# Rows folded with their mirror rows before a sequence transform, with the tokens reordered

## What was changed

Token s and token 576 - s share their cosine and have opposite sines. The change adds and subtracts these rows before the transform, so that it runs over 289 rows in three tiles (64, 128 and 97) and no longer over 576 in five. For that GpSimd folds columns over all tiles into `fold_mid`, five DMAs of SyncE's queue bring the upper rows onto their mirror partitions in `fold_rev`, and GpSimd then folds rows and the second column level. The queries are taken in an order in which tokens from 289 on are reversed within their blocks of 64, and the host puts the output back in order; the copies out of the banks become three instructions where they were two. The last pair's out rows are placed behind the first L1132 block. At the start, the loads of heads 2 and 3 and of the first two values are placed behind the copies of heads 0 and 1.

```diff
+FT = 3
...
+def fold_rows(t):
+    return (HD, P, HALF - HD - P)[t]
+
+
+def token_order():
+
+
+    order = np.arange(S)
+    for c in range(4, S // HD):
+        a = max(HD * c, HALF)
+        order[a:HD * c + HD] = order[a:HD * c + HD][::-1].copy()
+    return order
...
-    seq = np.zeros((2, P, NT, HALF), np.float32)
-    for t in range(NT):
-        rows, a = tile_rows(t), tile_start(t)
+    seq = np.zeros((2, P, FT, HALF), np.float32)
+    for t in range(FT):
+        rows, a = fold_rows(t), tile_start(t)
...
-        x_att = sb("x_att", [P, PAIRS, NT, P], stack=early)
+        x_att = sb("x_att", [P, PAIRS, FT, P], stack=early)
+        fold_mid = sb("fold_mid", [P, PPB, NT, P], stack=early)
+        fold_rev = sb("fold_rev", [P, PPB, FT, P], stack=early)
...
-                dve.wait_ge(folded, FOLD_STEPS * (b - 1))
+                dve.wait_ge(folded, FOLD_STEPS * (b - 2) + FOLD_LEVEL)
...
-        FOLD_PARTS = (NT + 1) // 2
-        FOLD_STEPS = 4 * FOLD_PARTS + 2
+        FOLD_LEVEL = 8
+        FOLD_STEPS = FOLD_LEVEL + 7
+        FOLD_SLOTS = 7
         FOLD_FROM = 13
+        REVERSE_DMAS = 5
         XF_DMAS = [16 * n for n in (9, 14, 23, 28)]
 
+
+        UPPER = HD * 5
+
+        def upper_blocks(a):
+            return a.rearrange("p (c i) -> p c i", i=HD)
...
+                def reverse(b):
+                    if b == 0:
+                        sp.wait_ge(cleared, 1)
+                    sp.wait_ge(folded, FOLD_STEPS * b + FOLD_LEVEL)
+                    for dst, src in ((fold_rev[1:HD + 1, :, 0:2, :], fold_mid[0:HD, :, 3:5, :]),
+                                     (fold_rev[0:1, :, 0:2, :], fold_mid[P - 1:P, :, 3:5, :]),
+                                     (fold_rev[HD + 1:P, :, 1, :], fold_mid[HD:P - 1, :, 3, :]),
+                                     (fold_rev[HD + 1:fold_rows(2) - 1, :, 0, :], fold_mid[fold_rows(2):P, :, 2, :]),
+                                     (fold_rev[1:HD, :, 2, :], fold_mid[HD:P - 1, :, 4, :])):
+                        sp.dma_start(dst, src).then_inc(reversed_in, 16)
+
                 load_head(0)
                 load_head(1)
-                load_head(2)
-                load_values(0)
-                load_head(3)
-                load_values(1)
                 for u in range(UNITS):
                     copy_high(u)
+                    if u == 0:
+                        load_values(0)
+                        load_head(2)
+                    if u == 1:
+                        load_head(3)
+                        load_values(1)
...
+                    b, n = divmod(u - FOLD_FROM, 2 * PPB)
+                    if b >= 0 and n == 2:
+                        reverse(b)
...
                 flatten(B - 2)
                 flatten(B - 1)
+                reverse(B - 1)
...
                 def fold(b, n):
                     q = PPB * b
-                    if n == 2 * FOLD_PARTS:
-                        low, high = x_raw[:, b % 2, 0:2, :, 0], x_raw[:, b % 2, 2:4, :, 0]
-                        nc.gpsimd.tensor_tensor(x_att[:, q + 1:q + 3, :, 0], low, high, ALU.subtract
-                                                ).then_inc(folded, 1)
-                        nc.gpsimd.tensor_tensor(x_att[:, q:q + 4:3, :, 0], low, high, ALU.add).then_inc(folded, 1)
-                        return
-                    part, level = divmod(n, 2)
-                    tiles = slice(2 * part, min(2 * part + 2, NT))
-                    mid = fold_mid[:, :, 0:tiles.stop - tiles.start, :]
+                    x = x_raw[:, b % 2, :, :, :]
+                    att = x_att[:, q:q + PPB, :, :]
+                    lower = fold_mid[:, :, 0:FT, :]
+                    upper = fold_rev[:, :, ::-1, :]
                     if n == 0:
                         pool.wait_ge(norm_done, PPB * (b + 1))
-                    if b or n:
-                        pool.wait_ge(folded, FOLD_STEPS * b + 2 * n)
-                    if level == 0:
-                        low, high = x_raw[:, b % 2, 0:2, tiles, 1:P], x_raw[:, b % 2, 3:1:-1, tiles, P - 1:0:-1]
-                        sums, differences = mid[:, 0:2, :, 1:P], mid[:, 2:4, :, 1:P]
+                        nc.gpsimd.tensor_tensor(fold_mid[:, 0:4:3, :, 0], x[:, 0:2, :, 0], x[:, 2:4, :, 0], ALU.add
+                                                ).then_inc(folded, 1)
+                        nc.gpsimd.tensor_tensor(fold_mid[:, 1:3, :, 0], x[:, 0:2, :, 0], x[:, 2:4, :, 0], ALU.subtract
+                                                ).then_inc(folded, 1)
+                    if n < 3:
+                        tiles = (slice(3, 5), slice(1, 3), slice(0, 1))[n]
+                        low, high = x[:, 0:2, tiles, 1:P], x[:, 3:1:-1, tiles, P - 1:0:-1]
+                        nc.gpsimd.tensor_tensor(fold_mid[:, 2:4, tiles, 1:P], low, high, ALU.subtract
+                                                ).then_inc(folded, 1)
+                        nc.gpsimd.tensor_tensor(fold_mid[:, 0:2, tiles, 1:P], low, high, ALU.add).then_inc(folded, 1)
+                    elif n == 3:
+                        pool.wait_ge(reversed_in, 16 * REVERSE_DMAS * (b + 1))
+                        for a, c, op in ((0, 2, ALU.add), (2, 3, ALU.subtract), (3, 4, ALU.add)):
+                            nc.gpsimd.tensor_tensor(att[:, a:c, :, 0], lower[:, a:c, :, 0], upper[:, a:c, :, 0], op
+                                                    ).then_inc(folded, 1)
+                        nc.gpsimd.tensor_tensor(lower[:, 0:2, :, 1:P], lower[:, 0:2, :, 1:P], upper[:, 0:2, :, 1:P],
+                                                ALU.add).then_inc(folded, 1)
+                    elif n == 4:
+                        nc.gpsimd.tensor_tensor(lower[:, 2:4, :, 1:P], lower[:, 2:4, :, 1:P], upper[:, 2:4, :, 1:P],
+                                                ALU.subtract).then_inc(folded, 1)
+                        pool.wait_ge(folded, FOLD_STEPS * (b + 1) - 2)
                     else:
-                        low, high = mid[:, 0:4:2, :, 1:P], mid[:, 1:4:2, :, P - 1:0:-1]
-                        sums, differences = x_att[:, q:q + 4:2, tiles, 1:P], x_att[:, q + 1:q + 4:2, tiles, 1:P]
-                    nc.gpsimd.tensor_tensor(differences, low, high, ALU.subtract).then_inc(folded, 1)
-                    nc.gpsimd.tensor_tensor(sums, low, high, ALU.add).then_inc(folded, 1)
+                        low, high = lower[:, 0:4:2, :, 1:P], lower[:, 1:4:2, :, P - 1:0:-1]
+                        if n == 5:
+                            nc.gpsimd.tensor_tensor(att[:, 0:4:2, :, 1:P], low, high, ALU.add).then_inc(folded, 1)
+                        else:
+                            nc.gpsimd.tensor_tensor(att[:, 1:4:2, :, 1:P], low, high, ALU.subtract
+                                                    ).then_inc(folded, 1)
+                            pool.wait_ge(folded, FOLD_STEPS * (b + 1))
+                    if n == 2:
+                        pool.wait_ge(folded, FOLD_STEPS * b + FOLD_LEVEL)
 
                 for u in range(UNITS):
                     split(u)
                     b, n = divmod(u - FOLD_FROM, 2 * PPB)
-                    if b >= 0 and n <= 2 * FOLD_PARTS:
+                    if b >= 0 and n < FOLD_SLOTS:
                         fold(b, n)
-                        pool.wait_ge(folded, FOLD_STEPS * b + 2 * n + 2)
-                for n in range(UNITS - FOLD_FROM - 2 * PPB * (B - 2), 2 * FOLD_PARTS + 1):
+                for n in range(UNITS - FOLD_FROM - 2 * PPB * (B - 2), FOLD_SLOTS):
                     fold(B - 2, n)
-                for n in range(2 * FOLD_PARTS + 1):
+                for n in range(FOLD_SLOTS):
...
-                            nc.scalar.activation(y_even[:, m, S * b + HALF:S * b + S], src[:, HALF - 2:0:-1],
-                                                 ACT.Copy).then_inc(ev_even, 1)
+                            nc.scalar.activation(y_even[:, m, S * b + HALF:S * b + UPPER], src[:, S - UPPER + 1:HALF - 1],
+                                                 ACT.Copy)
+                            nc.scalar.activation(upper_blocks(y_even[:, m, S * b + UPPER:S * b + S]),
+                                                 upper_blocks(src[:, 1:S - UPPER + 1])[:, ::-1, :], ACT.Copy
+                                                 ).then_inc(ev_even, 1)
...
+                nc.vector.memset(fold_rev[:, :, :, :], 0.0)
...
                     for b in range(2):
-                        nc.vector.tensor_scalar(y_nyq[:, S * b:S * b + HALF], psum[6 + g][0:2, 0:HALF],
+                        src = psum[6 + g][0:2, :]
+                        nc.vector.tensor_scalar(y_nyq[:, S * b:S * b + HALF], src[:, 0:HALF],
                                                 batch_sel[:, b:b + 1], None, ALU.mult)
-                        m = nc.vector.tensor_scalar(y_nyq[:, S * b + HALF:S * b + S], psum[6 + g][0:2, HALF - 2:0:-1],
+                        nc.vector.tensor_scalar(y_nyq[:, S * b + HALF:S * b + UPPER], src[:, S - UPPER + 1:HALF - 1],
```

(44 more changed lines are left out.)

## The program it belongs to

```python
def _attn_ref(q, k, v):                 # (4, 8, 576, 64) each
    scores = scale * np.matmul(q, k.transpose(0, 1, 3, 2))
    mask = block_i >= block_j           # blocks of 64 tokens
    ...
    return np.matmul(attn, v).astype(np.float32)

def _moe_ref(x, w_ch1, w_ch2):          # x (4, 576, 512), w (512, 2048), (2048, 512)
    X = np.fft.fft(x, axis=1)
    X = np.fft.fft(X, axis=2)
    u = x + np.real(X).astype(np.float32)
    ...
    ch = np.maximum(un @ w_ch1, 0.0) @ w_ch2
    return (u + ch).astype(np.float32)

def _moe2_ref(x, U, V, w_ch1, w_ch2):   # U (576, 32), V (32, 576)
    u = x + (x.transpose(0, 2, 1) @ U @ V).transpose(0, 2, 1)
    ch = np.maximum(u @ w_ch1, 0.0) @ w_ch2
    return (u + ch).astype(np.float32)
```

## The kernel as it stood

| | before |
|---|---|
| time, median of 3 | 1114.34 us |
| profiled execution: its own time | 1114.33 us |
| profiled execution: span | 1112.4 us |
| TensorE matmul busy | 1089.9 us (98%) |
| GpSimd busy | 669.0 us (60%) |
| ScalarE busy | 489.9 us (44%) |
| VectorE busy | 393.1 us (35%) |
| granted TensorE clock, mean | 1.0 |
| chain that ended last, TensorE's share | 96% |
| attention, from the first matmul to the first transform | 14.57 to 190.67 us |
| transforms over tokens and columns begin, `g` = 0 | 190.67, 215.82 us |

### Its profile

One profiled execution on the slowest core, in us unless ns is written; L12 is line 12 of the kernel. 1 busy time (PEld: TensorE's weight loads), 2 busy tenths in 40 slices (PEclk: granted clock), 3 DMA queues, 4 the chain that ended last, 5 costly groups with the idle time before them and its releaser, 6 DMA issues.

```text
span 1112.4 us, 17722 instructions
## 1 busy us (share of the span) xinstructions
PE 1089.9 (98%) x6100; PEld 948.8 (85%) x6100; DVE 393.1 (35%) x778; ACT 489.9 (44%) x1078; POOL 669.0 (60%) x597
## 2 busy tenths in 40 slices
PE   4999999999999999999999999999999999999998
PEld 3888887668999999899998996899999999999897
DVE  5898995345323222232232114233112121121211
ACT  5777775123443444344433433344434434444432
POOL 6578985433666666566665662465655665566564
PEclk9999999999999999999999999999999999999999
DMA  9769876801000000000000431000000000000000
GB/s 268 206 206 233 224 181 158 275 17 48 1 1 1 1 1 1 1 0 0 0 0 0 133 126 45 1 1 29 1 1 29 1 29 0 0 28 0 29 1 29
DMA packets 34219, 64.01 MB, mean 58 GB/s; under 512 B 3494, under 2 KB 12712, under 8 KB 34152
## 3 DMA queue, kind: packets, MB, share of 16 engines
q1 hardware_dynamic: 34072, 62.84, 19.8%
q10 hardware_dynamic: 80, 0.29, 0.1%
HBM read 44.25 MB, written 4.72 MB: 44 GB/s over the span
## 4 chain that ended last, share of the span: by engine, by line
PE 96%; DMA 2%; DVE 1%; SPq 1%; issue 0%; POOL 0%; ACT 0%; DVEq 0%; POOLq 0%
PE banks_ps L501 36%; PE banks_ps L515 36%; PE banks_ps L269 5%; PE banks_ps L400 4%; PE banks_ps L1144 4%; PE banks_ps L349 3%; PE banks_ps L1163 2%; PE banks_ps L639 2%; PE banks_ps L530 1%; DMA q_mask<-q_pair 1%; PE banks_ps L343 1%; PE banks_ps L1166 1%; PE banks_ps L421 1%; SPq L699 1%; PE banks_ps L1132 0%; DMA raw<-kq 0%
## 5 line engine op out<-in xcount | busy, mean ns | idle before, releaser
L555 POOL TENSOR_TENSOR w_lo<-w_raw,w_hi 128x512 fp32r<-128x512 f32 x192 | 248.8, 1296 | 266.5 <-ACT w_hi L551 266.5
L586 DVE SCALAR_TENSOR_TENSOR h_lo<-banks_ps,h_hi 128x384 fp32r<-128x384 f32 x192 | 107.0, 557 | 545.3 <-ACT h_hi L582 545.3
L564 POOL TENSOR_TENSOR w_lo<-w_raw,w_hi 128x512 fp32r<-128x512 f32 x192 | 247.4, 1289 | 42.5 <-ACT w_hi L560 41.2
L501 PE MATMUL banks_ps<-inT_hi,w_hi 128*128 128x384 f32 x768 | 260.6, 339 | 0.0
L501 PE MATMUL banks_ps<-inT_hi,w_lo 128*128 128x384 f32 x768 | 258.7, 337 | 0.0
L501 PE MATMUL banks_ps<-inT_lo,w_hi 128*128 128x384 f32 x768 | 257.8, 336 | 0.0
L515 PE MATMUL banks_ps<-w_hi,h_lo 128*128 128x512 f32 x576 | 227.8, 396 | 0.0
L515 PE MATMUL banks_ps<-w_lo,h_hi 128*128 128x512 f32 x576 | 227.4, 395 | 0.0
L515 PE MATMUL banks_ps<-w_hi,h_hi 128*128 128x512 f32 x576 | 224.9, 390 | 0.0
L582 ACT ACTIVATE h_hi<-banks_ps 128x384 fp32r<-128x384 f32 x192 | 94.5, 492 | 265.2 <-PE banks_ps L501 265.2
L560 ACT ACTIVATE w_hi<-w_raw 128x512 fp32r<-128x512 f32 x192 | 121.0, 630 | 155.5 <-PE banks_ps L515 155.5
(11 more groups left out here) (98 smaller groups left out, 1104.4 us busy)
## 6 DMA issues: line engine op xcount, KB each, us to landing
raw<-kq SPq DMA_DIRECT2D x32, 576.0 KB, 5.5
v_sb<-v_tiles SPq DMA_DIRECT2D x16, 320.0 KB, 5.8
k_mask<-k_pair SPq DMA_DIRECT2D x32, 144.0 KB, 4.3
q_mask<-q_pair SPq DMA_DIRECT2D x32, 144.0 KB, 5.0
w_raw<-w1a SPq DMA_DIRECT2D x16, 256.0 KB, 5.6
w_raw<-w2a SPq DMA_DIRECT2D x16, 256.0 KB, 5.7
w_raw<-w1b SPq DMA_DIRECT2D x16, 256.0 KB, 2.6
w_raw<-w2b SPq DMA_DIRECT2D x16, 256.0 KB, 2.9
```

Of the source, the lines that this page charges most:

```text
L501: m = nc.tensor.matmul(hid_ps[r][:, 0:CN], a[:, r, kd, :], b[:, parity, kd, :], start=kd == 0 and b is inT_hi and a is w1_hi, stop=kd == K ...
L555: nc.gpsimd.tensor_tensor(w1_lo[:, slab % 2, :, :], w1_raw[:, slab, :, :], w1_hi[:, slab % 2, :, :].bitcast(F32), ALU.subtract).then_inc(w ...
L564: nc.gpsimd.tensor_tensor(w2_lo[:, slab % 2, :], w2_raw[:, slab, :], w2_hi[:, slab % 2, :].bitcast(F32), ALU.subtract).then_inc(w2_lo_done, 1)
L586: nc.vector.scalar_tensor_tensor(h_lo[:, slab % 2, :], hid_ps[slab % 2][:, 0:CN], 0.0, h_hi[:, slab % 2, :].bitcast(F32), ALU.max, ALU.sub ...
```

## Forecast, written ahead of the run

TensorE was taken to bound the changed stretch, except in batches 0 and 1, which wait for VectorE. Start 4.3, first half -1.4 and second half 10 sum to 12.9 us off 1114.3: 1101.4, likeliest 1101.5, range 1095 to 1108 us.

## Measured

New time over old: 1.0465, so slower.

The kernel with the change takes 1166.53 us (median of 4, 1162.21 to 1170.08) beside 1114.43 us before: a ratio of 1.0465, 95% interval 1.0427 to 1.0503. The profiled execution has a span of 1165.4 us.

The account below looks back on a forecast made before the run.

Parts of the forecast that it names:

- The wait itself: First transform, batches 0 and 1: small tables land late behind last reversal; TensorE lacks banks near 199, waits 13 us.
- What comes behind the wait: Transform groups after TensorE's wait: they run on at the shortened pace, so this half loses only 1.4 us.
- three groups later it is at 217.3: First transform after the wait: TensorE reaches 217.3 us, where before it was at 215.9; loss 1.4 us.
- gain all of: Transform, batches 2 and 3: tables and folds in hand, so 8 x 1.13 + 1.0 = 10 us gained.
- The gain a group: First transform: three row tiles take 1.70 us instead of 2.83, saving 1.13 us on each of 16 groups.
- the way to slower: Attention: reversals on the copies' queue, GpSimd stopped, stall four batches 5 us each: 1121.5 us; chance of slower 0.04.
- The start: First loads: two heads and no values ahead of the awaited copy; TensorE starts at 10.3, not 14.57 us, gaining 4.3.

## Afterwards

### Why the prediction was wrong

The kernel was forecast at 1101.5 us, faster, and took 1166.53 us, slower by 52.1 us. The main cause is TensorE's clock: a wait of 13.6 us in the first half of the transform over tokens let the granted clock fall to half, and the three-tile matmuls behind it did not bring it back, so that the rest of both transforms, 50.2 us of work at full clock, took 92.9 us. With the wait taken away (small tables loaded first, the last reversal left out) the clock stayed at 1.00 and the kernel took 1109.39 us; with the wait left and the row tiles merely widened to 128 rows by zeros, the clock came back after some 5 us and it took 1119.3 us (some 6 us of that gain are shorter groups and not the clock). Why the matmuls of the changed kernel did not bring the clock back stays open.

- **The wait itself: right in its mechanism, in part by luck in its length.** The forecast said that the small tables would land late behind the last reversal, and that TensorE would run out of banks near 199 us and wait 13 us. It waited 13.56 us, ahead of the sixth group. But TensorE ran out of banks 11.7 us after its first matmul of the transform and not 8.4, and VectorE started 22.4 us after that matmul and not 18.6: two misses that nearly cancel. The forecast's own 1.70 us a group would have put the end of the fifth group near 200.8 us and made the wait some 11 us.
- **What comes behind the wait: the step that failed.** The forecast went on "three groups later it is at 217.3", at 1.70 us a group, and let the second half "gain all of" 10 us. It priced a wait at its own length. The groups behind it took 3.49 us each, and the clock was 0.50 for 98 us of busy TensorE. In the transforms this cost 92.9 - 50.2 = 42.7 us, in the feed-forward layers 2.3 us more. The trace of before could not show it, since TensorE never waited within its transforms; but the forecast had named a wait of 13 us and asked nothing about the clock. The Trainium skill's page "TensorE: Matmul & The Clock Gate", section "What's actually happening", says that the throttled state is the default and that activity releases it. The fall agrees with this trace (1.00 up to the wait, 0.50 within it). The release does not, if activity is taken for what the profile counts as busy: 98 us of that did not bring the clock back here, and for that the measurement decides.
- **That both halves are needed** was learned by a miss. The kernel before, given a wait of 11.7 us at the same place, took 1128.1 us beside 1114.5 us: its clock fell too, but one five-tile group brought it back in 5.4 us. And filling the wait with discarded matmuls up to 2.8 us saved only 8 us (1158.6 us): the clock fell all the same.
- **The gain a group: mis-sized.** Three tiles of 64, 128 and 97 rows were taken as three fifths of 2.83 us, 1.70; they took 1.86. The price of a group is not in proportion to its tiles. Two tiles fewer saved 2.83 - 1.86 = 0.97 us, 0.485 a tile; by that three tiles cost 1.46 us and either kind of group 0.40 us more. With all three tiles at 128 rows a group took just 1.46 us, so the 0.40 us go with tiles that differ in their number of rows. Without the wait the transforms took 61.8 us where they took 78.7 before, 16.9 us less and not 20.
- **Attention: priced at nothing, and wrong.** The reversals' delay of attention stood only as the way to slower, 5 us a batch. Attention grew from 176.1 to 192.2 us. With the wait in the transforms taken away it still took 193.2 us and the kernel 1109.4; with all other reversals left out as well it took 180.2 us and the kernel 1096.2. So they cost some 13 us, in two steps ahead of the ninth and thirteenth pair of heads (17.6 and 15.1 us between pairs, 10.9 and 10.4 without). Half clock behind TensorE's waits is part of these steps, by my estimate up to 5 us. The rest of the growth is about what the earlier start costs attention: with the order of loads alone changed in the kernel before, it took 180.9 us. The forecast's mechanism, GpSimd and the queue held up, was the right one; it should have been in the sum.
- **The start: right in its size, wrong in its worth.** The first matmul came at 9.79 us, forecast 10.3. But TensorE then waited 3.6 us ahead of the second head's scores, whose copies were issued at 9.71 and 10.34 us, hardly earlier than before (9.82 and 10.45), and the second pair was 2.3 us later than before. The order of loads alone left the kernel before neither faster nor slower: 1115.05 us beside 1114.27 (ratio 1.0005, 0.9995 to 1.0016).

The balance of the spans: start -4.8, attention +16.1, transforms -16.9 of less work, +13.6 of wait and +42.7 of half clock, layers +2.2, together 52.9 us of 53.0.

### What to carry to other kernels

Where a forecast itself says that TensorE will wait, price the wait twice: its length, and the half clock of what stands behind it until something brings the clock back. Whether it comes back depends on the matmuls that follow: here groups of three tiles of 128 rows did it in about 5 us, groups of one tile of 64 and four of 128 in 5.4 us, and groups of 64, 128 and 97 rows not in 28 us at a stretch. When work is taken off an engine, look first at what shares the queue with the transfers that the new path adds, and at which small load now lands last.

### What the runs showed of the hardware

- A stream of three-tile groups holds the clock (1.00 over 61.8 us without a wait) and yet did not win it back in the changed kernel (0.50 over 98 us behind one). The transform over columns (matmuls of 128 rows, and some of 2, by 128 or 129 columns) did not win it back there either: 24.7 us at half clock where it takes 13.7. In the run with the wait partly filled by discarded matmuls the clock did come back inside such a stretch, at 310 us. Whether it is the rows that matter, or that groups of full rows follow one another sooner, is not told apart, since widening the tiles changed both.
- More rows were faster: at full clock a group of three tiles of 128 rows came every 1.46 us (206.86, 208.32), one of 64, 128 and 97 rows every 1.86 us.
- The length of a wait alone did not say whether the clock would fall. It fell behind waits of 2.78 us between the transform's groups and of 2.77 us ahead of the thirteenth pair of the changed kernel. In the run with discarded matmuls, a wait of 2.94 us early in attention (it ended at 21.42 us) left it at 1.00. In the kernel before with the changed order of loads it fell behind 1.13 us, with waits of 0.6 us ahead of it; it was 0.52 from 191.0 to 194.5 us and 1.00 again behind that.
